# Turned keys behind the attention rows, state products a turn later, and q's product with the state in f16 parts

### What does this kernel compute?

```python
# r, k, v, w: [4 batches, 8 heads, 768 steps, 48]
for t in range(S):
    kt, vt, rt, wt = (k[:, :, t], v[:, :, t], r[:, :, t], w[:, :, t])
    cur = np.einsum('bhd,bhe->bhde', u[None] * kt, vt)
    y[:, :, t] = np.einsum('bhd,bhde->bhe', rt, state + cur)
    state = wt[:, :, :, None] * state + np.einsum('bhd,bhe->bhde', kt, vt)
...
h = x @ w_in                                   # 384 -> 2048
g = np.maximum(h, 0.0) + alpha * np.minimum(h, 0.0)
x = g @ w_out                                  # 2048 -> 384
...
expert_idx = np.argmax(x @ w_gate, axis=1)     # 8 experts
out = gate_w * (np.maximum(x @ w1[e], 0.0) @ w2[e])
```

### What does the change do?

In the turns of phase one, the keys are turned behind the rows of their chunk (turn 4c + 2, not 4c + 1), and the state's products come a turn later, behind the turned rows (4c + 3). From the second half on, q and the state are each split into a high and a low f16 part, by ScalarE and VectorE, and q's product with the state becomes three f16 products into the same accumulation. q's parts lie in the buffer of the turned keys' source, and the buffer of the diagonal's values goes from three parts to two. Cut:

```diff
-        cv = sb("cv", [128, NC, H, D], F32)
+        cv = sb("cv", [128, 2, H, D], F32)
         st = sb("st", [128, NP, 2 * D], F32)
         st_dec = sb("st_dec", [128, NP, 2 * D], F32)
+        st_h = sb("st_h", [128, NP, 2 * D], F16)
+        st_l = sb("st_l", [128, NP, 2 * D], F16)
...
+        q_parts = shared[:, 2 * NC * CW:3 * NC * CW].bitcast(F16).rearrange("p (c s n) -> p c s n", c=NC, s=2)
...
+        parts = lambda b, half, c: 5 * b + NC * half + c
+        in_parts = lambda b, half, c: half + c > 0 and b + half > 0
...
-                if not (isinstance(m, int) and m < NC):
-                    pool.wait_ge(y_evac, UP + m - 2)
-                pool.tensor_tensor(cv[:, c, :, :], v_sb[:, c, :].rearrange("p (h d) -> p h d", h=H),
+                if m > 1:
+                    pool.wait_ge(y_evac, UP + m - 1)
+                pool.tensor_tensor(cv[:, m % 2, :, :], v_sb[:, c, :].rearrange("p (h d) -> p h d", h=H),
...
+                if m > 4:
+                    act.wait_ge(y_ready, UP + m - 1)
...
+            def q_high(b, half, c):
+
+                n = 6 * b + 3 * half + c
+                act.wait_ge(qt_done, n + 1)
+                act.wait_ge(kt_ready, parts(b, half, c))
+                act.activation(q_parts[:, (c + 2) % NC, 0, :], qt[:, c, :], ACT.Copy, scale=QS / G).then_inc(qh_done, 1)
+
+            def state_high(b, half, c):
+
+                act.wait_ge(st_done, 5 * b + NC * half + c + 1)
+                act.wait_ge(y_ready, UP + 6 * b + 3 * half + c + 1)
+                act.activation(st_h[:, :, :], st[:, :, :], ACT.Copy, scale=G / QS).then_inc(sth_done, 1)
...
-                            if f % 4 == 0 and f > 0 and update(nh, c):
+                            if f % 4 == 1 and f > 3 and update(nh, c):
                                 turned_k(nb, nh, c, b_s)
+                            if not start and f in (5, 9):
+                                q_high(nb, nh, c + 1)
+                            if start and f in (2, 6, 10):
+                                q_high(nb, nh, f // 4)
                             if f == 2 and nh == 1:
                                 decayed_state(nb, nh, 0)
                             if f % 4 == 2 and f > 3:
                                 turned_x(nb, nh, c, b_y)
-                                if c + 1 < NC and update(nh, c + 1):
-                                    decayed_state(nb, nh, c + 1)
+                            if f in (7, 11, 15) and update(nh, (f - 7) // 4):
+                                state_high(nb, nh, (f - 7) // 4)
+                            if f in (8, 12) and update(nh, f // 4 - 1):
+                                decayed_state(nb, nh, f // 4 - 1)
                             if start and f == 6:
                                 gate_cols_high(1, late_cols)
                             if f == 3:
                                 v_high(nb, nh, 1)
-                            if f == (9 if start else 5):
+                            if f == (9 if start else 6):
                                 decayed_keys(nb, nh, 2)
...
+            def q_low(b, half, c):
+
+                dve.wait_ge(qh_done, parts(b, half, c) - 2)
+                dve.scalar_tensor_tensor(out=q_parts[:, (c + 2) % NC, 1, :], in0=qt[:, c, :], scalar=QS / G,
+                                         in1=q_parts[:, (c + 2) % NC, 0, :], op0=ALU.mult, op1=ALU.subtract
+                                         ).then_inc(ql_done, 1)
+
+            def state_low(b, half, c):
+
+                dve.wait_ge(sth_done, parts(b, half, c) - 1)
+                dve.scalar_tensor_tensor(out=st_l[:, :, :], in0=st[:, :, :], scalar=G / QS, in1=st_h[:, :, :],
+                                         op0=ALU.mult, op1=ALU.subtract).then_inc(stl_done, 1)
...
                         if f % 4 == 0 and f > 0:
                             if not start:
                                 att_low(nb, nh, c, 1, b_y)
-                            if update(nh, c):
-                                low_k(nb, nh, c, b_s)
                         if f % 4 == 1 and f > 3:
                             y_rows(nb, nh, c, b_y)
                             if update(nh, c):
-                                state(nb, nh, c, b_s)
+                                low_k(nb, nh, c, b_s)
                         if start and f == 6:
                             gate_cols_low(1, late_cols)
                         if f % 4 == 2 and f > 3:
                             low_x(nb, nh, c, b_y)
+                            if update(nh, c):
+                                state(nb, nh, c, b_s)
+                        if f == 2 and in_parts(nb, nh, 0):
+                            state_low(nb, 0, 2)
+                            q_low(nb, nh, 0)
+                        if f == (7 if start else 6):
+                            q_low(nb, nh, 1)
+                        if f == (11 if start else 10):
+                            q_low(nb, nh, 2)
+                        if f in (8, 12):
+                            state_low(nb, nh, f // 4 - 2)
...
-                if update(half, c):
+                if state_tile is not None and update(half, c):
                     state_add(b, half, c, state_tile)
-                if earlier_chunks:
+                if in_parts(b, half, c):
+                    pe.wait_ge(ql_done, parts(b, half, c) - 2)
+                    pe.wait_ge(stl_done, parts(b, half, c) - 2)
+                elif earlier_chunks:
                     pe.wait_ge(st_done, 5 * b + NC * half + c)
                 for p in range(NP):
-                    if earlier_chunks:
+                    if in_parts(b, half, c):
+                        at, ck = tile[:, 96 * p:96 * p + 96], slice(p * C, (p + 1) * C)
+                        qh, ql = q_parts[:, (c + 2) % NC, 0, ck], q_parts[:, (c + 2) % NC, 1, ck]
+                        pe.matmul(at, qh, st_h[:, p, :], start=True, stop=False)
+                        pe.matmul(at, qh, st_l[:, p, :], start=False, stop=False)
+                        pe.matmul(at, ql, st_h[:, p, :], start=False, stop=False)
+                    elif earlier_chunks:
                         ck = slice(p * C, (p + 1) * C)
                         pe.matmul(tile[:, 96 * p:96 * p + 96], qt[:, c, ck], st[:, p, :], start=True, stop=False)
...
-                                if f % 4 == 1 and update(nh, c):
-                                    pe.wait_ge(att_l_done, 2 * n + 1)
-                                    turn_k(nb, nh, c, b_s)
                                 if f % 4 == 2:
-                                    attend(nb, nh, c, b_y, b_s)
+                                    attend(nb, nh, c, b_y, None)
+                                    if update(nh, c):
+                                        turn_k(nb, nh, c, b_s)
                                 if f % 4 == 3:
                                     if c == 1 and not start:
                                         pe.wait_ge(y_evac, UP + n + 1)
...
                                         pe.wait_ge(y_evac, UP + n + 1)
                                         turn_late_cols()
                                     turn_x(nb, nh, c, b_y)
+                                    if update(nh, c):
+                                        state_add(nb, nh, c, b_s)
...
```

More of the change, by code:

```diff
@@ L275, in build @@
         khat_done = sem("khat_done")
+        qh_done = sem("qh_done")
+        ql_done = sem("ql_done")
+        sth_done = sem("sth_done")
+        stl_done = sem("stl_done")
         rk_done = sem("rk_done")
@@ L337, in build @@
         update = lambda half, c: not (half == 1 and c == NC - 1)
+        parts = lambda b, half, c: 5 * b + NC * half + c
+        in_parts = lambda b, half, c: half + c > 0 and b + half > 0
         TILE_BEFORE = [max(i for i in range(f) if HB[i] == HB[f]) if HB[f] in HB[:f] else
                        max(i for i in range(NF) if HB[i] == HB[f]) - NF for f in range(NF)]
-        HI_AT, HI_AT_START, HI_AT_END = [0, 4, 6, 8, 9, 10, 12, 14], [11, 12, 13, 14], [0, 1] + list(range(3, 13))
+        HI_AT, HI_AT_START, HI_AT_END = [0, 4, 5, 8, 9, 10, 12, 14], [11, 12, 13, 14], [0, 1] + list(range(3, 13))
         LO_AT, LO_AT_START, LO_AT_END = [4, 5, 7, 8, 9, 10], [12, 13, 14, 15], [0, 1] + list(range(3, 13))
-        HI_AT_SEVENTH, LO_AT_SEVENTH = [0, 4, 6, 8, 9, 10, 12, 13], [4, 5, 7, 8, 9, 10, 13, 14]
+        HI_AT_SEVENTH, LO_AT_SEVENTH = [0, 4, 5, 8, 9, 10, 12, 13], [4, 5, 7, 8, 9, 10, 13, 14]
         SEVENTH = 2 * B - 2
@@ L753, in v_high @@
                 if not (isinstance(m, int) and m < NC):
-                    act.wait_ge(y_ready, UP + m - 2)
+                    act.wait_ge(y_ready, UP + m - 1)
                 act.wait_ge(v_scaled, m + 1)
@@ L919, in _ @@
             gate_cols_high(0, b_gt[:, 0:8 * NE])
+            state_high(0, 0, 2)
             def body(b, first, last):
@@ L982, in body @@
                                 v_high(b + 1, half, 0)
```

(4 more changed lines are left out.)

### What did one profiled run look like?

The page is one execution under the profiler, slowest core; times in us unless marked ns, Lnnn a source line. Parts: engine busy times, 40 slices in busy tenths (PEclk is TensorE's granted clock), DMA queues, the critical chain, the costliest instruction groups (busy, mean ns, idle before and its releaser), DMA issues.

```text
span 758.9 us, 17816 instructions
## 1 busy us (share of the span) xinstructions
PE 726.3 (96%) x6751; PEld 508.7 (67%) x6751; DVE 429.6 (57%) x930; ACT 393.1 (52%) x825; POOL 405.0 (53%) x403
## 2 busy tenths in 40 slices
PE   4799999999999999999999999998999999999996
PEld 3446656666666666666666676566788788788784
DVE  8689757766676686666776654636333233333331
ACT  3685677767767767767857764542122122122210
POOL 7546597788779779779778776352111111111111
PEclk9999999999999999999999999999999999999999
DMA  8926656555557563672761447983799767766773
GB/s 320 412 108 204 200 196 217 181 184 179 189 182 263 185 214 117 213 250 89 246 223 71 167 153 251 371 310 131 244 413 415 289 210 223 265 234 224 249 252 120
DMA packets 42695, 170.09 MB, mean 224 GB/s; under 512 B 5198, under 2 KB 13136, under 8 KB 37104
## 3 DMA queue, kind: packets, MB, share of 16 engines
q1 hardware_dynamic: 30160, 108.18, 40.9%
q10 hardware_dynamic: 8928, 50.55, 19.2%
q0 software_dynamic: 3520, 10.17, 3.4%
HBM read 132.34 MB, written 37.33 MB: 224 GB/s over the span
## 4 chain that ended last, share of the span: by engine, by line
PE 63%; POOL 12%; DVE 8%; issue 7%; ACT 5%; DMA 4%; SPq 0%; ACTq 0%; POOLq 0%; DVEq 0%
PE bank L1918 5%; PE bank L1920 5%; PE bank L1919 5%; PE bank L1773 5%; PE bank L1884 5%; PE bank L1885 5%; PE bank L1886 5%; PE bank L1775 5%; PE bank L1774 5%; PE bank L1764 4%; PE bank L1761 4%; PE bank L1762 4%; POOL act_buf L622 3%; POOL arena L616 3%; DVE arena L1087 2%
## 5 line engine op out<-in xcount | busy, mean ns | idle before, releaser
L622 POOL TENSOR_TENSOR act_buf<-act_buf 128x384 f16<-128x384 f32 x128 | 119.4, 933 | 115.6 <-ACT act_buf L840 114.9
L1331 DVE SCALAR_TENSOR_TENSOR act_buf<-neg,slope,bank 128x384 f32<-128x384 f32 x128 | 77.9, 610 | 104.3 <-ACT neg L833 104.0
L715 POOL DMA_INDIRECT out_dram<-neg,dest x28 | 27.6, 986 | 201.4 <-DVE neg L1581 201.4
L1773 PE MATMUL bank<-arena,act_buf 128*128 128x392 f16 x384 | 126.5, 329 | 0.1
L1761 PE MATMUL bank<-xh,arena 128*128 128x384 f16 x384 | 125.5, 328 | 0.9 <-DVE arena L1077 0.9
L1775 PE MATMUL bank<-arena,act_buf 128*128 128x392 f16 x384 | 126.3, 329 | 0.0
L1774 PE MATMUL bank<-arena,act_buf 128*128 128x392 f16 x384 | 126.3, 329 | 0.0
L1762 PE MATMUL bank<-xl,arena 128*128 128x384 f16 x384 | 125.5, 328 | 0.0
L1884 PE MATMUL bank<-shared,arena 128*128 128x128 f16 x672 | 114.1, 219 | 1.7 <-DVE shared L1507 1.7
L833 ACT ACTIVATE neg<-bank 128x384 f32<-128x384 f32 x128 | 62.3, 487 | 101.9 <-PE bank L1764 100.9
L1886 PE MATMUL bank<-shared,arena 128*128 128x128 f16 x672 | 114.1, 219 | 0.0
(11 more groups left out here) (190 smaller groups left out, 1549.1 us busy)
## 6 DMA issues: line engine op xcount, KB each, us to landing
arena<-expert_split ACTq DMA_DIRECT2D x28, 1536.0 KB, 7.6
arena<-w_exp_dram SPq DMA_DIRECT2D x32, 768.0 KB, 5.9
expert_split<-arena SPq DMA_DIRECT2D x32, 768.0 KB, 4.2
arena<-expert_split SPq DMA_DIRECT2D x9, 1536.0 KB, 9.9
arena<-rk_in_dram SPq DMA_DIRECT2D x24, 512.0 KB, 6.9
arena<-rk_tok_dram SPq DMA_DIRECT2D x24, 384.0 KB, 4.4
arena<-w_dram SPq DMA_DIRECT2D x24, 256.0 KB, 5.9
shared<-route_rows ACTq DMA_DIRECT2D x31, 197.0 KB, 2.5
```

What stands on the lines that cost most here:

```text
L622: pool.tensor_tensor(gl[:, f % 4, :], gf[:, f % 4, :], gh[:, f % 4, :], ALU.subtract).then_inc(gl_done, 1)
L1773: pe.matmul(at, gh[:, f % 4, ts], woh[:, f, :], start=(f == 0), stop=False)
```

### How fast was the old version?

| | |
|---|---|
| time, median of 3 | 759.95 us (759.77 to 761.17) |
| profiled execution | 760.99 us, span 758.9 us |
| TensorE busy | 726.3 us (96%) |
| VectorE busy | 429.6 us (57%) |
| ScalarE busy | 393.1 us (52%) |
| GpSimd busy | 405.0 us (53%) |
| granted TensorE clock, mean | 0.991 |

### Faster or slower?

Change in run time: +2.4%.

The changed kernel takes 778.34 us (777.0 to 780.34, 4 runs) against 759.96 us: 1.0237 times the kernel before, 95% interval 1.0224 to 1.025. It is 18.4 us slower where 9.5 us faster was forecast. The profiled execution took 778.31 us, its span is 776.2 us.

A forecast was written before the change was run, and what follows sets the result against it. The prediction took TensorE to set the pace, busy 89.56 of 90 us between 290 and 380 us. From 759.95 us it took 11 us for the f16 products and added 1.5 for new waits: about 750.5 us, range 746.5 to 757.

The forecast's parts named there:

- The saving per product: TensorE, q's product with the state: three f16 products save 0.15 us per head pair, about 11 us over eighteen chunks.
- the allowance of 1.5 us for new waits on the split state or a late activation: TensorE: 1.5 us added to the forecast time for waits on the split state or a late activation.
- about two turns from its sum to its use: ScalarE and VectorE: the order of the added copies gives the state about two turns between sum and use.
- They give the copies more room: Later key turns and state products: may recover some of 5.0 us TensorE waited for the keys' low part.
- VectorE's added work: Remainders of q and the state for 18 chunks: about 22 us of VectorE, beside TensorE's work.
- ScalarE's copies: Copies of q and the state for 18 chunks: about 20 us of ScalarE, beside TensorE's work.
- The way named to the other side: Copies ahead of the activation's steps: VectorE's 22 us become TensorE waits against 11 saved, about 771 us; slower overall given 0.09.

The follow-up runs named there:

- the parts made and not used: The change with all its copies, but TensorE takes the f32 product and does not wait for the state's low part; 771.34 us, 1.0149 of the kernel before.
- the parts alone: The change's split and copies, with keys turned and the state's products made at the old turns; 764.42 us, 1.008 of the kernel before.
- the same copies earlier: The change with the state's parts made at earlier turns and q's high part later in the first half; 786.6 us, 1.0362 of the kernel before.

### Why was the prediction wrong?

The main cause of the 18.4 us is that the split's copies stand late in the full, ordered queues of ScalarE and VectorE: TensorE stood 17.0 us for the state's low part, a wait that the kernel before does not have. 5.3 us of it lie in the first half's turns, 11.7 us in the later halves, where the state's products had been moved a turn later at the same time and left the copies no room before TensorE's use. In the first half the copies also held up other work. Taking the split out of the first half's turns and putting the moved pieces back at their old turns, with the split kept from the third half on, left 3.5 us of these waits and gave 757.25 us against 778.34, and 0.9964 (0.9946 to 0.9982) of the kernel before.

**The saving per product was right.** The prediction had the f32 pair at 0.28 us and three f16 products at 0.13, about 11 us over 18 chunks. The three products were measured at 0.13 us. In the five halves behind the first, TensorE's busy time fell from 296.35 to 290.82 us, 5.5 us, where twelve chunks at 0.6 us make 7.2. With the split alone, at the old turns, a later half (the mean of the fourth to the sixth) took 59.08 us against 59.82 before, even with the remaining waits counted.

**The step that failed is the allowance of 1.5 us for new waits on the split state or a late activation**, which rested on "about two turns from its sum to its use" for the state. TensorE waited 17.0 us on the state's low part alone, in 12 waits. Two turns are there, but an in-order queue hands them to what stands before. In a later half the state is summed at 337.1 us and its low part is done at 347.5; 1.8 us of that is the two new copies, and for most of the rest they stand behind the scores' copies, a reciprocal, a product and a turn of the hidden columns. Room has to be read from the queue at that place, not from the busy share: VectorE and ScalarE were busy for 73% of the stretch from 290 to 380 us, in which this happened.

**The moves were taken for free or better.** "They give the copies more room" held for the turned keys, whose low part TensorE waited for 0.6 us and not 5.0. (The prediction put most of those 5.0 us in the prologue; five of the seven waits, 3.7 us, lay in the turns.) But the moves alone, with the f32 product, took 764.53 us, 1.0067 of before. They take slack from the state: its sum comes a turn later, and TensorE comes to the row product sooner, since the turned keys and the state's products now stand behind it. In the kernel before it reaches q's product with the state 7.97 us after the scores of the same chunk began (294.77 to 302.74), in the changed one 7.01 us after (305.94 to 312.95). Alone the moves cost a later half 0.6 us and the split gained 0.7; together they lose 1.5. The two are not additive: with the split from the third half on, TensorE waited 11.7 us for the state's low part with the moves and 3.5 us without them. Each uses up the same slack.

**The first half was counted like the others.** It went from 66.78 to 77.18 us; without the split there it took 70.93, without the moves as well 68.09. So of the 10.4 us some 6 go with the split and 3 with the moves; 1.3 are left unexplained. The split's share is seen in two waits on the state's low part, 5.3 us together, and in one wait of 2.21 us before a chunk's scores: GpSimd makes q late in this half, ScalarE stood 2.16 us for it with q's high part in its order ahead of the copies that lead to the state, and VectorE and then TensorE waited in turn. The moves' share is seen in a wait of 2.08 us for the state's sum before the second chunk's scores, which is there with the moves alone. How far each wait makes up the loss is not shown; with q's high part later in ScalarE's order in this half (and the state's parts earlier) the half still took 74.05 us. Part of it may be the granted clock. It fell to half in a stretch of the first half of the changed kernel, behind a wait of 2.87 us, and of the kernel without the split there (0.58 from 69.95 to 74.00 us, behind a wait of 2.08 us), but neither in that of the kernel before nor in that of the kernel with the split from the third half on and the old turns, whose longest waits there are about 1.2 us. By half the stretch, an estimate, that is up to 1.7 us in the difference of either to the kernel before.

**VectorE's added work was mis-sized.** 22 us were taken from 0.69 us for a low part of 512 columns whose source lies in the matmul banks. The new low parts read both operands from SBUF and took 1.20 us for q and 0.96 us for the state in the mean: 21.6 and 17.3 us, 38.9 in all. The row for a like instruction was of another kind of source. ScalarE's copies, taken at 20 us, took 20.5 (11.2 for q, 9.3 for the state).

**The way named to the other side was near.** It had VectorE's added work turn up as TensorE's waits, at 771 us. The mechanism is close: the new waits are what the added copies brought. That the time is only 7 us short is in part luck, since it took for VectorE's work 22 us that were 38.9, and left out the cost of the moves.

A simpler rival, that the added copies are too much work anywhere, is refuted by the kernel with the split from the third half on and the old turns: the copies of 15 chunks are still made there, and at 757.25 us it is faster than before. Nor is it enough to make them earlier: with the state's high part one turn and its low part two turns earlier the kernel took 786.6 us; the state's low parts took 32.3 us beside GpSimd's work, not 17.3, and held up the ranks of the tokens, for which the next scores waited 12.9 us.

Open: the 3.4 us that were lost behind the last half's first scores were not tried (some 1.5 of them, an estimate, if the turns around these scores lost as much as the three halves before). Nor was the exchange of two smaller copies on ScalarE (the third chunk's decayed keys and a copy of expert weights) that the change brought along, nor its move of the decayed state's copies from turns 6 and 10 to 8 and 12, nor the smaller buffer of the diagonal's values; they are in all the changed kernels here.

### What carries over to other kernels?

Before adding a link between a result and its use, list what stands between them in the queue of each engine that makes the link, at that very turn, with durations; a busy share of 73% did not show it here. Two edits that each fit the slack may not fit together, so try them apart, and look at the first pass through a loop by itself, where inputs come late. A copy that waits for another engine does not only come late, it stops what stands behind it: 2.16 us in which ScalarE stood for q became 2.97 us of VectorE and 2.21 us of TensorE. And before a difference in one part of the program is put down to an edit, compare the granted clock of that part.

### What did the runs show of the hardware?

A low part on VectorE with both operands in SBUF took longer where GpSimd worked beside it. The changed kernel, one place in a later half:

```profile
322.02 1.51 DVE L1230 SCALAR_TENSOR_TENSOR shared<-shared 128x512 f16<-128x512 f32 x1
...
321.34 1.65 POOL L627 TENSOR_TENSOR arena<-arena 128x768 f16<-128x768 f32 x1
```

The shortest of these 18 instructions took 0.68 us. This one was issued at 322.02 and ended at 323.53, which is 0.54 us after GpSimd's ended (322.99): it looks as if it stood still until about then. The Trainium skill says so, in the page "SBUF — State Buffer", section "SBUF: two separate sides": a VectorE instruction with two such inputs and a GpSimd instruction that reads SBUF lock each other out of a port pair for the whole instruction. By that rule the trace agrees. It goes the other way as well: GpSimd had the same 403 instructions as before and was busy 416.8 us, not 405.0, which fits but was not separated from other causes. VectorE's low parts with a source in the matmul banks kept 0.69 us in both kernels, 687 ns in the mean over 48.

The prologue's length goes with the granted clock over it, in all eight traces: 47.97 to 48.06 us at 0.89 (the kernel before, the moves alone, the parts made and not used), 46.03 to 46.37 us at 0.93 (the change, the parts alone, the same copies earlier), 45.01 us at 0.96 and 44.21 us at 1.00 (the split from the third half on, with the new and the old turns). Kernels with the same prologue, as the change and the one with its parts not used, differ by 2.0 us there, so a single trace's prologue says little of an edit.
